# Attention stage with q and k given as transposed, zero-padded head pairs

## What was changed

The host hands over q and k already transposed: for each chunk and batch element 128 rows (two heads of 40, each padded with zeros to 64) by 4 pairs times 128 tokens. They are loaded as matmul operands: kT, qT, and qT once more in halves into `qD`, whose other halves are zeroed once. k and v come also as token rows, now of all heads. The transposes on TensorE and the copies on ScalarE are gone. The output gates come in six transfers of 128 rows by 5,120 bytes, issued by ScalarE; the input and forget gates in one transfer, the router weights in one. In the gate chain GpSimd takes the column term and the casts of the three parts.

```diff
@@ -82,15 +84,18 @@
         X = sb("X", [P, NT + 1, DM])
 
         bands = [slice(i * BH, (i + 1) * BH) for i in range(3)]
-        ig, fg, m, lf, G, col, rm, rest = (sb(x, [3 * BH, S]) for x in ("ig", "fg", "m", "lf", "G", "col", "rm", "rest"))
+        gate = sb("gate", [3 * BH, 2, S])
+        ig, fg = gate[:, 0, :], gate[:, 1, :]
+        m, lf, G, col, rm = (sb(x, [3 * BH, S]) for x in ("m", "lf", "G", "col", "rm"))
+        rest = [sb(f"rest{i}", [3 * BH, S]) for i in range(2)]
         G_parts, part = sb("G_parts", [3 * BH, S], BF), sb("part", [3 * BH, S], BF)
         pick_row = sb("pick_row", [3 * BH, BH], BF)
         mask = sb("mask", [P, P])
         eG, colT = sb("eG", [P, NC * BH]), sb("colT", [P, NC * BH])
-        q, k_ = (sb(x, [P, B, H, PW]) for x in "qk")
+        qT, kT = (sb(x, [P, B, PB, P]) for x in ("qT", "kT"))
+        qD = sb("qD", [P, B, PB, 2, P])
+        k_ = sb("k", [P, B, DM])
         v = sb("v", [P, B, H, V1])
-        qkT = sb("qkT", [P, QB, 2, PR, P])
-        qD = sb("qD", [P, QB, PR, 2, P])
         W = sb("W", [P, QB, HU, P])
         Pm = sb("Pm", [P, 2, HU, P])
         wv = sb("wv", [P, QB, HU, V1])
@@ -125,14 +131,20 @@
         @block.sync
         def _(sp):
             def tile_load(c, b, first):
-                rows = slice(0, P) if first else bass.ts(c, P)
                 if not first:
 
                     wait_done(sp, O_psum, c * UPC - UPC + 2 * b + 1)
                     sp.sem_inc(sp_carry, 1)
-                sp.dma_start(q[:, b, :, 0:D], a["q"][b, :, rows, :].rearrange("h t d -> t h d")).then_inc(in_qk[b], 16)
-                sp.dma_start(k_[:, b, :, 0:D], a["k"][b, :, rows, :].rearrange("h t d -> t h d")).then_inc(in_qk[b], 16)
-                sp.dma_start(v[:, b, :, 0:D], a["v"][b, :, rows, :].rearrange("h t d -> t h d")).then_inc(in_v[b], 16)
+                rows = bass.ds(c * (B * P) + b * P, P)
+                tokens = bass.ds(c * P + b * S, P)
+                sp.dma_start(kT[:, b, :, :].rearrange("p r t -> p (r t)"), a["kT"][rows, :]).then_inc(in_qk[b], 16)
+                for j in range(2):
+                    half = bass.ds(c * (B * P) + (b * P + PW * j), PW)
+                    sp.dma_start(qD[PW * j:PW * j + PW, b, :, j, :],
+                                 a["qT"][half, :].rearrange("p (r t) -> p r t", t=P)).then_inc(in_qk[b], 16)
+                sp.dma_start(qT[:, b, :, :].rearrange("p r t -> p (r t)"), a["qT"][rows, :]).then_inc(in_qk[b], 16)
+                sp.dma_start(k_[:, b, :], a["k"][tokens, :]).then_inc(in_qk[b], 16)
+                sp.dma_start(v[:, b, :, 0:D], a["v"][tokens, :].rearrange("t (h d) -> t h d", d=D)).then_inc(in_v[b], 16)
 
             def keep_x(c, b):
 
@@ -144,18 +156,9 @@
 
             for x in X_in:
                 sp.sem_inc(x, 32)
-            for half in bands:
-                sp.dma_start(ig[half, :], a["i_gate"].rearrange("b h t -> (b h) t")).then_inc(in_gate, 16)
-                sp.dma_start(fg[half, :], a["f_gate"].rearrange("b h t -> (b h) t")).then_inc(in_gate, 16)
-
-            for c in range(NC):
-                for b in range(B):
-                    sp.dma_start(X[:, c * B + b + 1, 0:DM].rearrange("p (h d) -> p h d", d=D),
-                                 a["o_gate"][b, :, c * P:(c + 1) * P, :].rearrange("h t d -> t h d")).then_inc(in_o[c], 16)
+            sp.dma_start(gate[:, :, :].rearrange("p g t -> p (g t)"), a["gates"]).then_inc(in_gate, 16)
             tile_load(0, 0, True)
-            for g, w in enumerate((a["moe_w_gate"], a["moe2_w_gate"])):
-                for j, (k0, kn) in enumerate(KT):
-                    sp.dma_start(wg[0:kn, g, j, :], w[k0:k0 + kn, :]).then_inc(in_wg, 16)
+            sp.dma_start(wg[:, :, :, :].rearrange("p g j e -> p (g j e)"), a["w_gates"]).then_inc(in_wg, 16)
             for b in range(1, B):
                 tile_load(0, b, True)
             with sp.Fori(1, NC) as c:
@@ -176,16 +179,29 @@
             pool.wait_ge(pg, 2)
 
             nc.gpsimd.memset(rm[:, :].rearrange("p (c t) -> p c t", t=P)[:, :, 0:1], 0.0).then_inc(consts, 1)
+            pool.wait_ge(consts, 1)
+            for j in range(2):
+                nc.gpsimd.memset(qD[PW * (1 - j):PW * (2 - j), :, :, j, :], 0.0).then_inc(zeroed, 1)
+                pool.wait_ge(zeroed, j + 1)
             nc.gpsimd.memset(C[:, :, :, :], 0.0).then_inc(consts, 1)
-            nc.gpsimd.memset(qD[:, :, :, :, :], 0.0).then_inc(consts, 1)
-            nc.gpsimd.memset(q[:, :, :, D:PW], 0.0).then_inc(consts, 1)
-            nc.gpsimd.memset(k_[:, :, :, D:PW], 0.0).then_inc(consts, 1)
             nc.gpsimd.memset(v[:, :, :, D:V1], 1.0).then_inc(consts, 1)
             nc.gpsimd.memset(xs[:, B - 1, :], 0.0).then_inc(consts, 1)
 
             nc.gpsimd.affine_select(out=mask[:, :], in_=mask[:, :], pattern=[[1, P]], compare_op=ALU.is_ge,
                                     fill=NEG, base=0, channel_multiplier=-1).then_inc(pg, 1)
             pool.wait_ge(pg, 3)
+            pool.wait_ge(m_done, 1)
+            nc.gpsimd.tensor_tensor(col[:, :], ig, m[:, :], ALU.subtract).then_inc(pg, 1)
+            pool.wait_ge(G_done, 1)
+            pool.wait_ge(pg, 4)
+            nc.gpsimd.tensor_tensor(col[:, :], col[:, :], G[:, :], ALU.subtract).then_inc(col_done, 1)
+            pool.wait_ge(col_done, 1)
+            for i, band in enumerate(bands):
+                if i:
+                    pool.wait_ge(rest_done, i)
+                    pool.wait_ge(parts_done, i)
+                nc.gpsimd.tensor_copy(G_parts[band, :], (G, *rest)[i][band, :]).then_inc(parts_done, 1)
+            pool.wait_ge(parts_done, 3)
             pool.wait_ge(colT_done, 1)
 
             def col_mask(c, k):
@@ -247,17 +263,6 @@
             for x in act_sems:
                 act.sem_inc(x, LEAD - (x is xT_done))
 
-            def copy_qk(c, k):
-                _, k, u = unit(c, k)
-                wait_done(act, T_psum, u)
-                wait_done(act, O_psum, u - QB)
-                nc.scalar.activation(qkT[:, k % QB, :, :, :].rearrange("p a r t -> p (a r t)"), p_T[:, :], ACT.Copy)
-                for j in range(2):
-                    half = slice(PW * j, PW * j + PW)
-                    x = nc.scalar.activation(qD[half, k % QB, :, j, :],
-                                             p_T[half, 0:PR * P].rearrange("p (r t) -> p r t", t=P), ACT.Copy)
-                x.then_inc(T_done, 1)
-
             def weights(c, k):
                 _, k, u = unit(c, k)
                 wait_done(act, C_done, u - QB)
@@ -276,18 +281,20 @@
 
             def step(c, k, last):
                 if not (last and k + 2 >= UPC):
-                    copy_qk(c, k + 2)
                     weights(c, k + 2)
                 if k >= 0 and k % 2 == 0:
                     copy_xT(c, k)
 
             for c in range(NC):
-                act.wait_ge(in_o[c], 16 * B)
+                act.dma_start(X[:, c * B + 1:c * B + B + 1, :].rearrange("p b n -> p (b n)"),
+                              a["o_gate"][c * P:(c + 1) * P, :]).then_inc(in_o[c], 16)
+            for c in range(NC):
+                act.wait_ge(in_o[c], 16)
                 for b in range(B):
                     x = X[:, c * B + b + 1, 0:DM]
                     nc.scalar.activation(x, x, ACT.Sigmoid).then_inc(gate_o, 1)
             act.wait_ge(colT_done, 1)
-            act.wait_ge(consts, 7)
+            act.wait_ge(consts, 4)
             nc.scalar.activation(eG[:, :], p_L[:, NC * BH:2 * NC * BH], ACT.Exp).then_inc(eG_done, 1)
             steps(act, step)
             copy_xT(NC - 1, UPC)
@@ -298,33 +305,26 @@
                 dve.sem_inc(x, LEAD - (x is L_done))
 
 
-            dve.wait_ge(in_gate, 96)
-            dve.wait_ge(consts, 1)
-            nc.vector.tensor_tensor_scan(m[:, :], fg[:, :], ig[:, :], NEG, ALU.add, ALU.max).then_inc(dg, 1)
-            nc.vector.memset(lf[:, 0:1], 0.0).then_inc(dg, 1)
-            dve.wait_ge(dg, 2)
-            nc.vector.tensor_tensor(lf[:, 1:S], fg[:, 1:S], m[:, 0:S - 1], ALU.add).then_inc(dg, 1)
-            nc.vector.tensor_tensor(col[:, :], ig[:, :], m[:, :], ALU.subtract).then_inc(dg, 1)
-            dve.wait_ge(dg, 3)
-            nc.vector.tensor_tensor(lf[:, 1:S], lf[:, 1:S], m[:, 1:S], ALU.subtract).then_inc(dg, 1)
-            dve.wait_ge(dg, 5)
-            nc.vector.tensor_tensor_scan(G[:, :], rm[:, :], lf[:, :], 0.0, ALU.mult, ALU.add).then_inc(dg, 1)
-            dve.wait_ge(dg, 6)
-            nc.vector.tensor_tensor(col[:, :], col[:, :], G[:, :], ALU.subtract).then_inc(dg, 1)
             for band in bands:
                 nc.vector.tensor_copy(pick_row[band, :], ident[band, band]).then_inc(dg, 1)
-
+            nc.vector.memset(lf[:, 0:1], 0.0).then_inc(dg, 1)
+            dve.wait_ge(in_gate, 16)
+            dve.wait_ge(consts, 1)
+            nc.vector.tensor_tensor_scan(m[:, :], fg, ig, NEG, ALU.add, ALU.max).then_inc(m_done, 1)
+            dve.wait_ge(m_done, 1)
```

(106 more changed lines are left out.)

## The program it belongs to

```python
def attention(q, k, v, i_gate, f_gate, o_gate):          # B=4, H=8, S=768, D=40, fp32
    C, n, m = zeros((B, H, D, D)), zeros((B, H, D)), full((B, H), -1e30)
    for t in range(S):
        kt, vt, qt = k[:, :, t], v[:, :, t], q[:, :, t]
        m_new = maximum(f_gate[:, :, t] + m, i_gate[:, :, t])
        f_stab = exp(f_gate[:, :, t] + m - m_new)
        i_stab = exp(i_gate[:, :, t] - m_new)
        m = m_new
        C = f_stab[:, :, None, None] * C + i_stab[:, :, None, None] * einsum('bhd,bhe->bhde', vt, kt)
        n = f_stab[:, :, None] * n + i_stab[:, :, None] * kt
        h = einsum('bhde,bhe->bhd', C, qt)
        denom = maximum(abs(einsum('bhd,bhd->bh', n, qt)), 1.0)[:, :, None]
        y[:, :, t] = sigmoid(o_gate[:, :, t]) * h / denom

def moe(x, w_gate, w1, w2):        # balanced assignment, 384 tokens for each of 8 experts, F=1024
    out[mask_e] = maximum(x[mask_e] @ w1[e], 0) @ w2[e]

def moe2(x, w_gate, w1, w2):       # expert by argmax of the logits, scaled by its softmax weight
    out[mask_e] = p[mask_e] * (maximum(x[mask_e] @ w1[e], 0) @ w2[e])

x = attention(...).transpose(0, 2, 1, 3).reshape(3072, 320)
result = moe2(moe(x, ...), ...)
```

## Where the time went without the edit

| what | us |
|---|---|
| median of 3 runs (lowest, highest) | 908.71 (906.72, 910.74) |
| the profiled execution's own time | 908.89 |
| span of its profile | 907.1 |
| TensorE's first transpose of q (L419) | starts at 34.02 |
| first weight load for the product with the values (L455) | starts at 40.94 |
| sigmoids of the output gates (L288), groups of four | start at 10.82, 14.77, 18.38, 21.98, 25.51, 29.18 |
| GpSimd, one operation each: L196, L207, L214, L222, L227 | 1.039, 0.464, 0.459, 0.452, 0.524 |
| GpSimd's idle time ahead of L227, in a unit | 0.27 |
| ScalarE, one operation each: L254, L257 (two a unit), L268 | 0.597, 0.372, 0.622 |

### One profiled run, no edit

The page is one execution under the profiler, slowest core; times in us unless marked ns, Lnnn a source line. Parts: engine busy times, 40 slices in busy tenths (PEclk is TensorE's granted clock), DMA queues, the critical chain, the costliest instruction groups (busy, mean ns, idle before and its releaser), DMA issues. The chain is left out here.

```text
span 907.1 us, 17497 instructions
## 1 busy us (share of the span) xinstructions
PE 742.6 (82%) x5236; PEld 687.9 (76%) x5236; DVE 518.2 (57%) x1627; ACT 347.0 (38%) x900; POOL 404.0 (45%) x553
## 2 busy tenths in 40 slices
PE   0499999999432978696876989995699997999897
PEld 0499999998222877575765879894699997999897
DVE  5277777776566655565656545537356363564462
ACT  2555555554010433041322334552335253255241
POOL 3277777775004625152442547666034142342341
PEclk9999999999555989696888989997699998999999
DMA  9955555550643222232122225345551616614510
GB/s 156 132 94 91 83 87 85 85 87 28 184 128 96 85 70 86 78 99 69 33 76 92 86 92 159 102 150 171 165 184 39 194 25 164 194 49 152 180 31 17
DMA packets 151001, 94.64 MB, mean 104 GB/s; under 512 B 112589, under 2 KB 141902, under 8 KB 150928
## 3 DMA queue, kind: packets, MB, share of 16 engines
q1 hardware_dynamic: 138016, 63.82, 30.6%
q10 hardware_dynamic: 8832, 17.30, 6.1%
q0 software_dynamic: 4080, 12.61, 4.4%
HBM read 74.51 MB, written 20.02 MB: 104 GB/s over the span
## 5 line engine op out<-in xcount | busy, mean ns | idle before, releaser
L542 POOL TENSOR_TENSOR parts_w2l<-all_w,parts_w2h 128x320 fp32r<-128x320 f32 x128 | 113.2, 900 | 135.8 <-ACT parts_w2h L529 135.4
L602 DVE SCALAR_TENSOR_TENSOR l_hl<-bank,l_hh 128x384 fp32r<-128x384 f32 (+1 forms) x168 | 83.0, 494 | 142.8 <-ACT l_hh L598 142.1
L598 ACT ACTIVATE l_hh<-bank 128x384 fp32r<-128x384 f32 (+1 forms) x168 | 73.8, 439 | 173.4 <-PE bank L583 169.2
L579 PE MATMUL bank<-l_xh,parts_w1h 128*128 128x384 f32 x256 | 95.6, 373 | 26.2 <-DVE l_hl L602 13.3
L580 PE MATMUL bank<-l_xl,parts_w1h 128*128 128x384 f32 x256 | 90.9, 355 | 0.0
L581 PE MATMUL bank<-l_xh,parts_w1l 128*128 128x384 f32 x256 | 90.5, 353 | 0.0
L536 POOL TENSOR_TENSOR parts_w1l<-all_w,parts_w1h 128x384 fp32r<-128x384 f32 x72 | 70.1, 1000 | 38.0 <-ACT parts_w1h L522 37.9
L1350 PE MATMUL bank<-parts_w2h,l_hh 128*128 128x320 f32 x192 | 73.6, 383 | 6.8 <-issue 6.8
L579 PEld LDWEIGHTS bank<-l_xh,parts_w1h 128*128 128x128 f32 x256 | 51.4, 201 | 32.3 <-issue 18.1
L589 PE MATMUL bank<-parts_w2h,l_hh 128*128 128x320 f32 x232 | 74.5, 321 | 0.0
L591 PE MATMUL bank<-parts_w2h,l_hl 128*128 128x320 f32 x232 | 71.6, 309 | 0.0
(11 more groups left out here) (261 smaller groups left out, 1971.9 us busy)
## 6 DMA issues: line engine op xcount, KB each, us to landing
all_w<-in_moe_w SPq DMA_DIRECT2D x10, 1280.0 KB, 6.3
all_w<-in_moe_w SPq DMA_DIRECT2D x10, 1024.0 KB
all_w<-in_moe_w ACTq DMA_DIRECT2D x6, 1280.0 KB, 13.1
all_w<-in_moe_w ACTq DMA_DIRECT2D x6, 1024.0 KB
all_w<-in_moe_w SPq DMA_DIRECT2D x20, 256.0 KB
rows<-parts_pad SPq DMA_DIRECT2D x8, 483.0 KB, 7.2
att_X<-in_o_gate SPq DMA_DIRECT2D x24, 160.0 KB, 4.0
att_q<-in_q SPq DMA_DIRECT2D x24, 160.0 KB, 3.2
```

The source lines that it names most:

```text
L542: ops.tensor_tensor(sh.w2l[:, r, p, :], sh.w2[:, p, :], sh.w2h[:, r, p, :].bitcast(FP), ALU.subtract).then_inc(sh.w2_low, 1)
L579: T.matmul(dst, sh.w1h[:, r, k, f], xh[:, k, :], start=k == 0, stop=False)
L598: return nc.scalar.activation(hh, src, ACT.Relu)
L602: return nc.vector.scalar_tensor_tensor(hl, src, 0.0, hh.bitcast(FP), ALU.max, ALU.subtract)
```

## Forecast, written ahead of the run

TensorE was taken to bound the attention stage, the only stage changed, by a small margin over GpSimd afterwards. 908.7 - 22 (transposes) - 4.5 (start) - 2.5 (fill) = 879.7; predicted 880 us, 8 times in 10 between 872 and 890.

## Timing with the edit

The edit saved 3.7% of the run time.

The changed kernel took 873.83 us, median of 4 runs (872.42 to 880.63), against 908.71 us before (906.72 to 910.74). The ratio is 0.963, 95% interval 0.958 to 0.968: some 35 us less.

What follows compares the result with a forecast made beforehand.

Steps and rivals of the forecast that it cites:

- TensorE is relieved of the transposes: Attention stage: q and k transposes leave every unit, 0.46 us each, 22 us over 48 units; TensorE still sets the pace.
- The start: Before TensorE's units: 8.9 MB at 300 GB/s takes 30 us, output gates in before its end; TensorE starts 4.5 us earlier.
- The fill: From TensorE's start to the first product with the values, 6.9 us before: some 2.5 us less without transposes and copies.
- The gate chain: At the start: the chain ends before TensorE begins its units, so changing it gives nothing.
- The strongest way to the other side: New loads at only 149 GB/s: tile 8.8 us, 24 us in all, start some 20 us longer, about 950 us; slower: 0.03.

## Review

### Why the prediction was right, and where its terms were off

The measured outcome is 874 us (873.8 and 874.0 in two comparisons) against 908.7: 35 us less. The forecast was 880 us, 29 us less, by three terms; a fourth was missing. That the sum came within 6 us is partly luck: one term was too large, one too small, and the two nearly cancel.

**Main cause: TensorE is relieved of the transposes.** The forecast: TensorE alone sets the pace, 0.46 us of a 3.9 us unit go, and nothing else takes over; 22 us. Measured: a tile of two units takes 7.00 us instead of 7.81, so 0.81 us x 24 = 19.4 us, over half of the gain. What TensorE does between the decay rows and the state update of a unit takes 2.54 us in both kernels; the transposes are what is gone. The measured tile is 0.11 us longer than the 6.89 us that were forecast. That the new loads are not behind this is shown: with 1600 KB a tile instead of 1088 KB, at 263 to 279 GB/s, the kernel took the same 874.0 us. The trace shows where the 0.11 us are. The end of a tile in the kernel before, then in the changed one (start us, duration us):

```profile
206.59 0.35 PE L460 MATMUL bank<-att_wv,att_k 128*40 128x41 f32 x8
206.87 0.55 PE L470 MATMUL bank<-all_ident,att_xs 128*128 128x128 f32 x3
```

```profile
170.56 0.53 POOL L243 TENSOR_TENSOR att_xs<-att_scaled,att_X 128x160 f32<-128x160 f32 x1 [0.27 <-POOL att_scaled L238]
170.83 0.35 PE L454 MATMUL bank<-att_wv,att_k 128*40 128x41 f32 x8
171.22 0.55 PE L464 MATMUL bank<-all_ident,att_xs 128*128 128x128 f32 x3
```

Once a tile TensorE transposes its output `xs`. It began that 0.28 us behind the state update before and begins it 0.39 us behind it now, because GpSimd's product `xs` ends only at 171.09 us. So TensorE no longer sets the pace quite alone. Ahead of that product in the same chain stands VectorE, and it changed too. Groups of VectorE's instructions by line between 100 and 160 us, before and then after (busy us and mean ns of one, then idle us before them):

```profile
L370 DVE SCALAR_TENSOR_TENSOR att_den<-att_num 128x4 f32<-128x4 f32 x15 | 2.6, 175 | 0.5
L372 DVE TENSOR_SCALAR att_den<-att_den 128x4 f32<-128x4 f32 x15 | 2.5, 170 | 0.5
```

```profile
L370 DVE SCALAR_TENSOR_TENSOR att_den<-att_num 128x4 f32<-128x4 f32 x17 | 6.0, 352 | 0.6
L372 DVE TENSOR_SCALAR att_den<-att_den 128x4 f32<-128x4 f32 x17 | 4.8, 282 | 0.6
```

Two tiny instructions went from 175 and 170 ns to 352 and 282 ns: with the shorter unit they now run while GpSimd does its products with v and C. VectorE is busy for 55 us of 60. The wait for `xs` is read from the trace; that these two instructions cause it was not tried.

**The start: right in kind, sized too small.** This is the step that was furthest off. The forecast: TensorE starts 4.5 us earlier, because 8.9 MB must move at 300 GB/s with the output gates in before the end. Measured: it starts at 23.79 us instead of 34.02, 10.2 us earlier. Windows of the changed kernel (start:end and length, TensorE's busy time, granted clock, DMA share, GB/s):

```profile
8.00:12.00 4.00, 0.00 (x0) 1.00 1.02 365
12.00:16.00 4.00, 0.00 (x0) 1.00 1.03 364
16.00:20.00 4.00, 1.29 (x12) 1.00 1.03 359
```

Large pieces moved at 359 to 365 GB/s, and far fewer bytes were ahead: SyncE's queue stood in the issue of the router weights from 7.16 to 17.14 us, so the loads of the second to fourth tiles (3.3 MB) were issued only from 17.18 us on. The prediction also took the sigmoids for what TensorE waited for before. They and the exponent had ended at 32.37 us; the last wait was for the router weights, which stood in the queue behind the 24 transfers of the output gates. The large transfers took away both waits. With the output gates put back into small pieces, ahead of the other loads, the kernel took 882.3 us, 8 to 10 us more: that is the price of this part, within the changed kernel. The kernel before with only the six large output-gate transfers gained 4.4 us, since its six small gate transfers then landed late (scan at 14.07 us instead of 7.07).

**The fill: right.** From TensorE's start to the first product with the values 2.5 us less were forecast; the weight load of that product now comes at 28.22, 4.5 us behind the start at 23.75, instead of 6.9 us: 2.4 us less. But the transposes of the first three units lie in this stretch, and the 22 us count them as well.

**The gate chain: right, by a narrow margin.** The forecast: the chain that turns the input and forget gates into sums ends before TensorE's start, and sharing it between two engines gives nothing. It ends at 22.85 us, just ahead of the exponent at 23.21 that TensorE waits for. With the chain on VectorE alone it ended at 20.95 us, and TensorE still started at 23.66 us; the kernel took 875.7 against 874.0 us, with intervals that overlap. VectorE's subtraction takes 2.45 us while GpSimd subtracts (2.50 us), and 0.95 us alone. The Trainium skill, page "GPSIMD Engine Reference", section Specifications, has the SBUF interfaces shared with VectorE and contention with VectorE instructions of two SBUF inputs; this trace agrees for that subtraction, 2.45 against 0.95 us.

**The missing term.** The expert layers behind the stage, untouched by the change, took 677.3 and 677.1 us in two profiles of the kernel before and 672.4 and 671.7 us in two of the changed one: 5 us that nobody forecast. TensorE's granted clock differs there (0.82 against 0.93 in one stretch of 30 us). With the gate chain back on VectorE alone it was 675.6 us, so part of the 5 us may be chance of the few profiles. The cause stays open.

**The balance**, from the second profiles of either kind, whose first units run at half speed for about equally long (score products of 1.91 and 2.02 us in the first 4 us, 1.08 us from the third unit on). The stage ends at 199.1 instead of 229.6 us, 30.5 us less: 9.8 from the start (24.05 instead of 33.87 us), 2.4 from the fill and 18.2 from the pace of the 45 units behind it. The layers add 5.4; that makes 35.9 us in the profiles, against 35 us of the medians. The forecast had 4.5, 2.5, 22 and nothing for the layers. So the pace fell 4 us short (2.6 by the tile of 7.00 us, the rest because three units' transposes were counted twice), the start gave 5 us more and the layers 5 us more. The strongest way to the other side, loads at 149 GB/s, did not occur: 190 GB/s flowed in the stage and 279 could.

### What to carry to other kernels

Where one engine is busy without a gap, the time its removed instructions delayed the next ones (0.46 us a unit here) times their number is a good forecast, if the next engines' work per unit is added up first and no unit is counted in two terms. At a start, list the chains that must end and what stands in each queue ahead of them, in order, and read from the trace which one is awaited last: here it was a small transfer at the back of a long queue. Six small transfers issued at the same time as large ones let their chain begin 7 us later, and giving the same bytes another order helped only the chain that was not last. A second profile of the same code tells which part of a difference is the kernel's: here 7.4 us of one profile were TensorE's slow first units.

### What the runs showed that was not expected

- TensorE's first units run at half speed for a time that differs from run to run of the same code: until 46 us in one profile, until about 31 us in another, both with a start at 24 us. The granted clock in the profile says 1.00 in both; the durations (2.02 against 1.08 us) tell it. With 73 products added in front of them, all units ran at full speed from the first.
- Products of 64 rows, two side by side, shortened the scores from 2.02 to 1.23 us at half speed, and TensorE never rose to, or never kept, the full clock although it was busy 100 us of 100: the kernel took 990 us, and 993 us with 73 added products in front, where the granted clock is 0.50. Whether it is the 64 rows themselves, the change between the two kinds of product or another part of that edit was not separated.
- VectorE's instructions stretch while GpSimd works beside them: 0.95 to 2.45 us for a subtraction of 96 x 767, 175 to 352 ns for an operation on 128 x 4. That GpSimd is stretched as well is not shown: its products with v and C take 465 and 463 ns beside them, 463 and 458 before.
